# The second block's first operands: an earlier load, and GpSimd's preparation in halves by slice

### Which function is being tuned?

```python
X = np.fft.fft(np.fft.fft(x, axis=1), axis=2).real        # x: (2, 3008, 256)
x = X.reshape(6016, 256)
h = x @ w_in                                              # 256 -> 2048
g = np.where(h > 0.0, h, np.exp(np.minimum(h, 0.0)) - 1.0)
x = g @ w_out                                             # 2048 -> 256
h = x @ w_in2                                             # 256 -> 2048
g = np.maximum(h, 0.0) + alpha * np.minimum(h, 0.0)
return g @ w_out2                                         # 2048 -> 256
```

### What does the change do?

On SyncE, the load of the second block's first tile goes ahead of the store of the first block's tile 4: it waits for `up_done` at 80 and for the stores of tiles 0 to 3 (`y_stored` at 64), and no longer for that of tile 4. On GpSimd, subtractions are done in two halves of 256 columns, and all the pieces are released one after another by `up_done`, from 2 to 16 slices into the last tile; before, each operand was released by one count, from 2 to 14 slices. The operations and the order of the operands are the same.

```diff
--- before.py
+++ after.py
@@ -290,25 +290,25 @@
             sp.wait_ge(u_stored, 32)
             load_u(0)
             load_u(1)
+            def load_y(t, m):
+                if m == TW:
+                    sp.dma_start(y_in[:, :], y_dram[t, :, :]).then_inc(y_loaded, 16)
+                else:
+                    s = y_dram[t, :, :].rearrange("p (a b c) -> p a b c", a=2, b=ND)
+                    d = y_in[:, :].rearrange("p (a b c) -> p a b c", a=2, b=ND)
+                    sp.dma_start(d[:, 0, :, :], s[:, 0, :, :]).then_inc(y_loaded, 16)
+                    sp.dma_start(d[:, 1, :, 0:m], s[:, 1, :, 0:m]).then_inc(y_loaded, 16)
+
             for t in range(NT - 1):
                 if t + 2 < NT:
                     sp.wait_ge(up_done, NF * (t + 1))
                     load_e(t + 2)
                     load_u(t + 2)
+                else:
+                    sp.wait_ge(up_done, NF * (NT - 1))
+                    sp.wait_ge(y_stored, 16 * (NT - 2))
+                    load_y(0, TW)
                 store(y_dram, t, t + 1, TW)
-            sp.wait_ge(up_done, NF * (NT - 1))
-            sp.wait_ge(y_stored, 16 * (NT - 1))
-
-            def load_y(t, m):
-                if m == TW:
-                    sp.dma_start(y_in[:, :], y_dram[t, :, :]).then_inc(y_loaded, 16)
-                else:
-                    s = y_dram[t, :, :].rearrange("p (a b c) -> p a b c", a=2, b=ND)
-                    d = y_in[:, :].rearrange("p (a b c) -> p a b c", a=2, b=ND)
-                    sp.dma_start(d[:, 0, :, :], s[:, 0, :, :]).then_inc(y_loaded, 16)
-                    sp.dma_start(d[:, 1, :, 0:m], s[:, 1, :, 0:m]).then_inc(y_loaded, 16)
-
-            load_y(0, TW)
             for n in range(len(W4_CUTS) - 1):
                 a, b = W4_CUTS[n], W4_CUTS[n + 1]
                 sp.wait_ge(w4_stored, 64)
@@ -461,30 +461,68 @@
             gp.dma_start(f32(W3b[:, :, :, :, :]), w3_dram[:, NP - 2:NP, :, :, :]).then_inc(w3_loaded[3], 16)
 
 
-            def ys0(q, part):
-                return YS[0][q][:, part, :]
-
-            def sum0(q, a, b):
-                gp.wait_ge(up_done, NF * LAST + 2 * Y0_ORDER.index(q) + 2)
-                chain(gp.tensor_tensor(YT[0][q][:, :], a, b, ALU.subtract))
-
-            def parts0(q, src):
-                gp.wait_ge(up_done, NF * LAST + 2 * Y0_ORDER.index(q) + 2)
-                chain(hi_of(ys0(q, 0), src))
-                gp.tensor_tensor(ys0(q, 1), src, f32(ys0(q, 0)), ALU.subtract).then_inc(y0_ready, 1)
+            def at_slice(r):
+                gp.wait_ge(up_done, NF * LAST + r)
+
+            def half(ap, h):
+                return ap[:, h * TW // 2:(h + 1) * TW // 2]
+
+            def sum0(q, a, b, halves=(0, 1)):
+                for h in halves:
+                    chain(gp.tensor_tensor(half(YT[0][q], h), half(a, h), half(b, h), ALU.subtract))
+
+            def hi0(q, src):
+                chain(hi_of(YS[0][q][:, 0, :], src))
+
+            def lo0(q, src, halves=(0, 1)):
+                for h in halves:
+                    ins = gp.tensor_tensor(half(YS[0][q][:, 1, :], h), half(src, h), half(f32(YS[0][q][:, 0, :]), h), ALU.subtract)
+                    if h == 0:
+                        chain(ins)
+                    else:
+                        ins.then_inc(y0_ready, 1)
+
 
             gp.wait_ge(y_loaded, 16)
-            parts0(0, y_block(1, 1))
-            sum0(4, y_block(1, 2), y_block(1, 1))
-            sum0(5, y_block(2, 2), YT[0][4][:, :])
-            parts0(4, YT[0][4][:, :])
-            sum0(3, y_block(2, 1), YT[0][5][:, :])
-            parts0(5, YT[0][5][:, :])
-            parts0(3, YT[0][3][:, :])
-            parts0(1, y_block(2, 1))
-            sum0(6, y_block(2, 2), y_block(1, 2))
-            parts0(6, YT[0][6][:, :])
-            parts0(2, y_block(2, 2))
+            x11, x12, x21, x22 = y_block(1, 1), y_block(1, 2), y_block(2, 1), y_block(2, 2)
+            yt = [YT[0][q][:, :] for q in range(NQ7)]
+            at_slice(2)
+            hi0(0, x11)
+            lo0(0, x11, (0,))
+            at_slice(3)
+            lo0(0, x11, (1,))
+            at_slice(4)
+            sum0(4, x12, x11)
+            at_slice(5)
+            hi0(4, yt[4])
+            at_slice(6)
+            sum0(5, x22, yt[4])
+            at_slice(7)
+            lo0(4, yt[4])
+            at_slice(8)
+            sum0(3, x21, yt[5])
+            at_slice(9)
+            hi0(5, yt[5])
+            lo0(5, yt[5], (0,))
+            at_slice(10)
+            lo0(5, yt[5], (1,))
+            hi0(3, yt[3])
+            at_slice(11)
+            lo0(3, yt[3])
+            at_slice(12)
+            hi0(1, x21)
+            lo0(1, x21, (0,))
+            at_slice(13)
+            lo0(1, x21, (1,))
+            sum0(6, x22, x12, (0,))
+            at_slice(14)
+            sum0(6, x22, x12, (1,))
+            hi0(6, yt[6])
+            at_slice(15)
+            lo0(6, yt[6])
+            at_slice(16)
+            hi0(2, x22)
+            lo0(2, x22)
 
 
             gp.wait_ge(ysl_ready, NQ7 * (LAST - 1))
```

More of the change, by code:

```diff
@@ L309, in load_y @@
                     sp.dma_start(d[:, 1, :, 0:m], s[:, 1, :, 0:m]).then_inc(y_loaded, 16)
-            load_y(0, TW)
+            for t in range(NT - 1):
+                if t + 2 < NT:
+                    sp.wait_ge(up_done, NF * (t + 1))
+                    load_e(t + 2)
+                    load_u(t + 2)
+                else:
+                    sp.wait_ge(up_done, NF * (NT - 1))
+                    sp.wait_ge(y_stored, 16 * (NT - 2))
+                    load_y(0, TW)
+                store(y_dram, t, t + 1, TW)
             for n in range(len(W4_CUTS) - 1):
```

### Where does the old version spend its time?

One profiled execution on the slowest core, in us unless ns is written; L12 is line 12 of the kernel. 1 busy time (PEld: TensorE's weight loads), 2 busy tenths in 40 slices (PEclk: granted clock), 3 DMA queues, 4 the chain that ended last, 5 costly groups with the idle time before them and its releaser, 6 DMA issues.

```text
span 967.1 us, 12289 instructions
## 1 busy us (share of the span) xinstructions
PE 949.3 (98%) x4394; PEld 789.3 (82%) x4394; DVE 791.9 (82%) x893; ACT 674.5 (70%) x909; POOL 168.5 (17%) x184
## 2 busy tenths in 40 slices
PE   7999999999999999998999999999999999999998
PEld 7887878888888878887888888888888888888887
DVE  5469997997997997899797888878879878878676
ACT  3369998998998998998765555555555555555554
POOL 3467231332421551026000000000000000000000
PEclk9979999999999999999999999999999999999999
DMA  9511040310312437131310110011011011000101
GB/s 248 160 49 40 1 153 1 108 45 1 110 44 95 141 113 301 81 120 44 109 39 1 44 44 1 1 44 43 1 44 44 1 36 47 0 1 1 44 1 38
DMA packets 12653, 59.01 MB, mean 61 GB/s; under 512 B 1922, under 2 KB 3102, under 8 KB 9008
## 3 DMA queue, kind: packets, MB, share of 16 engines
q1 hardware_dynamic: 8576, 32.26, 10.1%
q0 software_dynamic: 4016, 25.97, 7.3%
HBM read 34.32 MB, written 23.89 MB: 60 GB/s over the span
## 4 chain that ended last, share of the span: by engine, by line
PE 59%; DVE 1%; ACT 1%; issue 0%; DVEq 0%; ACTq 0%
PE ACC L655 9%; PE ACC L656 9%; PE ACC L657 9%; PE PQ L603 8%; PE PQ L604 8%; PE PQ L605 8%; PE ACC L623 2%; PE ACC L624 2%; PE ACC L628 2%; DVE Gl L976 1%; PE PQ L577 1%; PE PQ L578 0%; PE PQ L579 0%; PE PQ L585 0%; PE PQ L584 0%; PE PQ L583 0%
## 5 line engine op out<-in xcount | busy, mean ns | idle before, releaser
L623 PE MATMUL ACC<-Gh,W 128*128 128x512 f32 x372 | 145.8, 392 | 6.2 <-DVE Gl L976 4.1
L624 PE MATMUL ACC<-Gl,W 128*128 128x512 f32 x372 | 143.8, 387 | 0.0
L976 DVE SCALAR_TENSOR_TENSOR Gl<-G,Gh 128x1024 fp32r<-128x1024 f32 (+1 forms) x96 | 121.2, 1262 | 26.4 <-ACT Gh L778 26.0
L953 DVE SCALAR_TENSOR_TENSOR G<-H,G 128x1024 f32<-128x1024 f32 (+1 forms) x96 | 126.9, 1322 | 1.0 <-ACT G L799 1.0
L978 DVE TENSOR_TENSOR Gl<-G,Gh 128x1024 fp32r<-128x1024 f32 (+1 forms) x94 | 112.9, 1202 | 17.5 <-ACT Gh L780 17.0
L780 ACT ACTIVATE Gh<-G 128x1024 fp32r<-128x1024 f32 (+1 forms) x96 | 100.3, 1045 | 36.1 <-DVE G L968 30.5
L655 PE MATMUL ACC<-Gh,W 128*128 128x512 f32 (+1 forms) x324 | 124.7, 385 | 0.4 <-DVE Gl L1075 0.4
L657 PE MATMUL ACC<-Gh,W 128*128 128x512 f32 (+1 forms) x324 | 124.5, 384 | 0.0
L656 PE MATMUL ACC<-Gl,W 128*128 128x512 f32 (+1 forms) x324 | 124.5, 384 | 0.0
L968 DVE SCALAR_TENSOR_TENSOR G<-H,G 128x1024 f32<-128x1024 f32 (+1 forms) x95 | 114.4, 1204 | 3.3
L628 PE MATMUL ACC<-Gh,W 128*128 128x512 f32 x372 | 113.5, 386 | 0.0
(11 more groups left out here) (128 smaller groups left out, 1819.8 us busy)
## 6 DMA issues: line engine op xcount, KB each, us to landing
w_scratch<-stage POOLq DMA_DIRECT2D x4, 1792.0 KB, 7.2
xr<-in_x SPq DMA_DIRECT2D x16, 384.0 KB, 13.2
raw<-in_w POOLq DMA_DIRECT2D x24, 256.0 KB, 5.4
W3a<-w_scratch POOLq DMA_DIRECT2D x3, 1792.0 KB, 10.8
y_scratch<-y_st SPq DMA_DIRECT2D x5, 1024.0 KB, 4.0
y_in<-y_scratch SPq DMA_DIRECT2D x5, 1024.0 KB, 4.7
out_y<-y_st SPq DMA_DIRECT2D x5, 1024.0 KB, 3.9
w_scratch<-stage POOLq DMA_DIRECT2D x4, 1024.0 KB, 5.0
```

What stands on the lines that cost most here:

```text
L623: mm(o, W2[:, f, 0, sl], Gh[:, j, c:c + w], start=f == 0, stop=False)
L624: mm(o, W2[:, f, 0, sl], Gl[:, j, c:c + w], start=False, stop=False)
L953: stt(G[:, j, 0:n], H[:, j, 0:n], 0.0, G[:, j, 0:n], ALU.max, ALU.add).then_inc(g_ready, 1)
L976: stt(Gl[:, j, 0:n], G[:, j, 0:n], bias, f32(Gh[:, j, 0:n]), ALU.add, ALU.subtract).then_inc(lo_ready, 1)
```

### How long did it take before?

| what | value |
| --- | --- |
| median of three runs | 968.4 us |
| the profiled execution's own time | 968.86 us |
| its span | 967.1 us |
| TensorE busy | 949.3 us (98%) |
| VectorE busy | 791.9 us (82%) |
| ScalarE busy | 674.5 us (70%) |
| GpSimd busy | 168.5 us (17%) |
| granted TensorE clock, mean | 0.995 |
| store of tile 4's results issued | 417.31 us |
| load of `y_in` for the second block issued | 423.01 us |
| GpSimd's first operation on it | 427.8 us |
| GpSimd busy from 427.80 to 448.00, and from 448.00 to 465.00 | 19.48 us, 5.86 us |
| VectorE busy from 403.00 to 415.30, a stretch of three slices | 10.69 us of 12.30 |

### Did it help?

About level: a run takes 0.4% less time than it did.

The changed kernel took 965.73 us in the median of seven runs (962.31 to 966.33), the kernel before, run beside it, 969.21 us (968.07 to 971.07). The ratio is 0.996, with a 95% interval from 0.9947 to 0.9974, so 2.5 to 5.1 us less. In a second set of twelve runs the ratio was 0.9971 (0.9958 to 0.9983). The profiled span went from 967.1 to 964.5 us.

The account below looks back on a forecast made before the run. The prediction took the first block's last tile to wait for VectorE's Gl, stretched by GpSimd's late work. From 968.4 us, 2.7 us regained and 0.3 us given up, 2.4 us in all, gave 966.0 us, range 964.5 to 968.0.

Parts of the forecast that it names:

- TensorE loses 4.2 us in nine slices to GpSimd's work: First block's last tile: nine slices take 38.82 us, nine clean ones 34.65 us; the loss coincides with GpSimd working without pause.
- the load would be issued near 401 us instead of 423 and land before slice 2: SyncE's load, no longer waiting for the last store, can go at about 401 us instead of 423, landing before slice 2.
- VectorE's stretch is 0.33 us for each us of GpSimd: Last tile: VectorE stretched 6.5 us during 19.5 us of GpSimd; at 1.7 us a slice, about 0.55 us.
- The 0.5 us to spare in a slice: VectorE, busy 10.69 of 12.30 us in three clean slices, had about 0.5 us to spare in each.
- 2.7 of the 4.2 us come back and 0.3 are given up: Last tile: 2.7 us regained by spreading GpSimd's work, 0.3 us lost to halves' extra instructions and slices 2 to 6.
- the later last operand costs nothing: Last operand made after slice 16, near 468 us instead of 460; its product comes some 9 us on, no visible cost.
- The way to the slower side: GpSimd overlaps VectorE in all 15 slices, last pieces delay the second block's first pair: 969.5 us; chance 0.05 slower by over 0.2%.
- The sum: Whole kernel: 968.4 us less 2.4 us gives 966.0 us.

### Why the direction and the time were right and the size of the gain was not

The main cause: before the change GpSimd's subtractions of 512 columns made G and Gl wait for up to 1.12 us each. G and Gl are VectorE's two long operations of a slice and take 1.08 and 1.09 us by themselves; a slice has 0.55 us to spare, and so slices of 3.85 us became up to 4.93 us. In the kernel before, TensorE's pauses in the last tile are waits for Gl (us in total, times, longest), and in the changed kernel there are none of these. The view names 2.7 of the 4.15 us that came back:

```profile
PE ACC L623 <- DVE Gl L976: 2.7, 4, 0.8
```

The change did away with that in two ways at once, and each was enough alone. The measure is the last 13 slices of the first block's last tile, 54.53 us before and 50.38 us after the change. With nothing but the subtractions split into two halves of 256 columns they took 50.38 us. With seven of the eleven subtractions whole again, but loaded early and released in step with the slices, they took 50.38 us as well. This second way needs both its parts: the early load with the old release took 51.59 us, the finer release with the late load and those seven whole 51.44 us.

- **That TensorE loses 4.2 us in nine slices to GpSimd's work.** Right. The changed kernel's 13 slices are 4.15 us shorter, and none is longer than a clean one.
- **That the load would be issued near 401 us instead of 423 and land before slice 2.** Right on the moment: 402.16 us, and GpSimd's first operation at 410.46 us was released by a slice, not by the load. But it was taken for the heart of the change, and it isn't. The early load alone gave 2.94 us in the trace; the halves and the release by slice alone, with the load at 423.53 us, gave 3.58 us, the same as both together.
- **That VectorE's stretch is 0.33 us for each us of GpSimd, 0.55 us a slice once the work is spread.** This step failed. The stretch isn't a rate. G and Gl each wait for what is left of one GpSimd instruction: at most 1.12 us for a subtraction of 512 columns, 0.56 us for one of 256, 0.43 us for the instruction that makes a high part, less when it is already under way, and nothing when it is over before they start. In the changed kernel the stretch was zero in the middle of the tile. In the kernel with halves alone GpSimd was busy for 34.67 us of 37.2 and TensorE lost nothing; by the rate VectorE would have been stretched by 11 us, and G and Gl together were by about 5 us. The 0.5 us to spare in a slice was right (0.55 us measured), though it was read from a stretch whose three slices take 4.08 us each.
- **That 2.7 of the 4.2 us come back and 0.3 are given up for extra instructions and for slices 2 to 6.** The term was mis-sized: 4.15 us came back, and nothing was lost in slices 2 to 6. In the changed kernel, with its early load, the reason is the moment of release. `up_done` releases a piece when VectorE starts on H, its first operation of a slice, and H takes the same 692 ns with GpSimd at work as without; then VectorE has a pause of 0.46 us. Pieces of up to 1.57 us are over when Gl starts, as these timelines of the changed kernel show (VectorE, then GpSimd):

```profile
434.18 0.69 DVE L985 TENSOR_TENSOR H<-PQ,Qs 128x512 f32<-128x512 f32 x1
434.79 0.55 DVE L986 TENSOR_TENSOR H<-PQ,Qs 128x384 f32<-128x384 f32 x1
435.80 1.09 DVE L1014 SCALAR_TENSOR_TENSOR Gl<-G,Gh 128x896 fp32r<-128x896 f32 x1 [0.46 <-ACT Gh L816]
```

```profile
434.23 1.57 POOL L472 TENSOR_TENSOR YT<-y_in,YT 128x256 f32<-128x256 f32 x2 [2.22 <-PE PQ L623]
```

- **That the later last operand costs nothing.** Wrong by 0.57 us. The operand was in time for its product, but its pieces, 0.62 and 1.57 us long from 465.06 us on, ran into Gl:

```profile
466.63 1.65 DVE L1014 SCALAR_TENSOR_TENSOR Gl<-G,Gh 128x896 fp32r<-128x896 f32 x1 [0.47 <-ACT Gh L816]
```

  ScalarE's next operation waits for that Gl; behind it comes ScalarE's copy that seeds a bank, and for the copy waits the third product, where TensorE paused for 0.82 us instead of 0.25. With the last half released by the block's last G, Gl took 1.09 us and the pause was 0.25 us again. The way to the slower side named this place, with 1 us.
- **The sum.** 2.4 us were forecast, 3.58 us are in the trace (4.15 less 0.57). That the predicted 966.0 us lies so close to the measured 965.73 us is in part luck: the kernel before took 969.21 us in the comparison and not 968.4 us, and this made up for most of what the gain was forecast too small.

The Trainium skill, SBUF — State Buffer, section "Who interferes with whom", says that a VectorE instruction with two inputs in SBUF and a GpSimd instruction that reads SBUF shut each other out, whichever starts first, until it is over. It also says that a VectorE instruction with at most one input in SBUF, outside the modes that use two ports, is not concerned. The traces agree: Gl and G, with two SBUF inputs, wait by no more than one GpSimd instruction, as its size has it (1.12 and 0.56 us), and H, with one input in PSUM, keeps 691 to 692 ns in every kernel. The longest wait is some 0.2 us shorter than the instruction's undisturbed span (1.12 against 1.29 us, 0.56 against 0.74 us).

Where VectorE has no pause, one sum fits its slices, from H to H: 3.30 us and the hits. With G hit by 1.10 us and Gl by 0.53 us it gives 4.93 us (measured 4.93 us in the kernel before); with Gl hit by 0.40 and G by 1.09 us 4.79 us (measured 4.79 us there). The first slices of a burst still hold a pause of VectorE and are longer (5.48 us where the sum gives 5.33), and after a long slice VectorE catches up at 3.29 us. Small excesses do not show at once, since `down1` runs three slices behind: where the halves met both G and Gl (1.63 and 1.15 us) VectorE took 3.92 us for a slice and TensorE still 3.85.

The worst case shows what size and moment do together: with the pieces held back until Gl, and seven subtractions whole, the kernel took 971.08 us, ratio 1.0022 (1.0008 to 1.0037), and 55.67 us for the 13 slices. With halves at the same moment it was 965.18 us and 50.39 us.

Much of the timings' spread lies ahead of what was changed. Two profiled runs of the changed kernel reach the first matmul of `down1` in the first tile at 66.76 and 62.78 us. From 60 to 70 us TensorE's granted clock is 0.78 of full speed in the one and 1.00 in the other. Executions with a mean granted clock of 0.998 took 3.4 us less than those with 0.994 to 0.996 (965.99 and 969.41 us, the medians of the kernel before). Compared among executions of 0.994 to 0.996 alone, the gains by time agree with those of the traces within 0.8 us in every kernel.

What stays open: whether subtractions that are all whole would be as harmless in step, since four of the eleven were split over two slices in every such kernel; and whether halves for W4's preparation are worth anything, for which 0.3 us in one profile, against a spread of 1.2 us in that stretch among kernels alike in it, is no answer.

### What carries over to other kernels?

When a helper engine slows another one, read single instructions before taking an average: if an operation waits for at most one of the helper's instructions, what counts is the longest single instruction against what the slice has to spare. Cutting it in two can give the whole gain, at the price of more helper time. Then look where in the cycle the helper is released: here pieces of up to 1.57 us cost nothing when they were released as VectorE started on an operation that they don't disturb. And when a change has two parts, run each alone: here small pieces were enough, pieces at the right moment were enough too, and the early load, once there were halves, brought nothing.

### What did the runs show of the hardware that was not expected?

A GpSimd subtraction of 512 columns held VectorE's operations with both inputs in SBUF up by at most 1.12 us, though it takes 1.29 us when nothing is in its way; one of 256 columns, 0.74 us long by itself, by at most 0.56 us. Halves cost GpSimd itself little, 1.56 us for two against 1.29 us for a whole one, and they let VectorE in between. The waiting goes both ways: a half that starts while Gl or G is at work is shown with 1.42 to 1.64 us instead of 0.74.
